# Three slots of the second preparation ahead of the first attention, and the first expert weights asked for ahead of the rows

**Profiler page.** The page is one execution under the profiler, slowest core; times in us unless marked ns, Lnnn a source line. Parts: engine busy times, 40 slices in busy tenths (PEclk is TensorE's granted clock), DMA queues, the critical chain, the costliest instruction groups (busy, mean ns, idle before and its releaser), DMA issues.

```text
span 1173.9 us, 15782 instructions
## 1 busy us (share of the span) xinstructions
PE 1072.4 (91%) x5314; PEld 782.5 (67%) x5315; DVE 641.5 (55%) x1094; ACT 545.9 (47%) x723; POOL 133.0 (11%) x102
## 2 busy tenths in 40 slices
PE   1767999999999799999899999999488999999997
PEld 1767666666676476677566676655377788778875
DVE  4884398698599489688688744455311111111111
ACT  6542576776685487587487454465100011011000
POOL 0000021011121112112112100000000000000000
PEclk9955699999999899999899999999789999999999
DMA  9854204404404501701700620292277545554553
GB/s 289 228 128 82 61 2 91 91 17 86 102 1 88 117 1 41 162 1 41 162 1 1 118 92 1 76 371 79 91 280 242 187 158 191 188 177 172 198 184 134
DMA packets 68325, 138.87 MB, mean 118 GB/s; under 512 B 4883, under 2 KB 53668, under 8 KB 67488
## 3 DMA queue, kind: packets, MB, share of 16 engines
q1 hardware_dynamic: 44592, 69.36, 24.7%
q10 hardware_dynamic: 20336, 59.21, 14.8%
q0 software_dynamic: 3328, 9.47, 2.1%
HBM read 98.55 MB, written 21.32 MB: 102 GB/s over the span
## 4 chain that ended last, share of the span: by engine, by line
PE 65%; DVE 21%; issue 6%; ACT 4%; DMA 3%; ACTq 0%; DVEq 0%; POOL 0%; SPq 0%; POOLq 0%
PE PB L1385 16%; PE PB L1398 13%; PE PB L1516 12%; PE PB L1505 12%; PE PB L1324 3%; PE PB L1339 3%; DVE ST L859 2%; DVE mw L1086 2%; PE PB L1303 2%; PE PB L1335 2%; DVE mt L1087 2%; DMA re_sb<-xs 1%; DVE tmp L853 1%; DVE ST L853 1%; PE PB L1354 1%
## 5 line engine op out<-in xcount | busy, mean ns | idle before, releaser
L1385 PE MATMUL PB<-xT,win_sb 128*128 128x384 f32 x768 | 272.9, 507 | 8.4 <-DVE mt L1089 8.4
L1398 PE MATMUL PB<-wout_sb,g_sb 128*128 128x392 f32 x768 | 269.8, 501 | 4.9 <-DVE g_sb L1097 4.9
L1385 PEld LDWEIGHTS PB<-xT,win_sb 128*128 128x128 f32 x768 | 147.2, 198 | 103.1 <-issue 13.1
L1398 PEld LDWEIGHTS PB<-wout_sb,g_sb 128*128 128x128 f32 x768 | 144.6, 194 | 102.2 <-DVE g_sb L1097 6.9
L1505 PEld LDWEIGHTS PB<-im_sb,win_sb 128*128 128x128 f32 x1344 | 156.0, 194 | 11.8 <-DMA win_sb<-w 4.7
L1505 PE MATMUL PB<-im_sb,win_sb 128*128 128x128 f32 x1344 | 156.3, 277 | 4.4 <-DMA win_sb<-w 4.4
L1516 PE MATMUL PB<-ST,tmp 128*128 x448 | 150.9, 491 | 0.0
L1516 PEld LDWEIGHTS PB<-ST,tmp 128*128 128x128 f32 x448 | 83.7, 192 | 52.9 <-issue 1.8
L1086 DVE SCALAR_TENSOR_TENSOR mw<-mw,coef,PB 128x768 f32<-128x768 f32 x64 | 64.5, 1007 | 98.5 <-ACT mt L586 98.5
L586 ACT ACTIVATE tmp<-PB 128x512 f32<-128x512 f32 x28 | 16.7, 597 | 208.7 <-PE PB L1505 208.7
L586 ACT ACTIVATE mw<-PB,coef 128x768 f32<-128x768 f32 x64 | 57.5, 899 | 111.9 <-PE PB L1385 111.2
(11 more groups left out here) (172 smaller groups left out, 1255.3 us busy)
## 6 DMA issues: line engine op xcount, KB each, us to landing
win_sb<-w ACTq DMA_DIRECT2D x30, 1536.0 KB, 6.3
xs<-k_sb SPq DMA_DIRECT2D x8, 1351.0 KB, 14.9
ST<-tmp SPq DMA_DIRECT2D x48, 193.5 KB, 5.1
ST<-tmp SPq DMA_DIRECT2D x48, 192.0 KB, 7.9
ST<-w ACTq DMA_DIRECT2D x4, 1536.0 KB, 9.6
ST<-w SPq DMA_DIRECT2D x4, 1536.0 KB, 10.1
re_sb<-xs ACTq DMA_DIRECT2D x29, 193.0 KB, 2.6
re_sb<-re_t SPq DMA_DIRECT2D x8, 576.0 KB, 5.2
```

The lines of the kernel that those rows point to most:

```text
L1385: ins = mm(H2[:, i % 2, :], win_sb[:, k, i * 128:(i + 1) * 128], xT[:, h, k, :], start=(k == 0), stop=(k == KT - 1))
L1398: ins = mm(PB[:, B_X2[t], 0:DM + E], g_sb[:, i % NG, t * 128:(t + 1) * 128], wout_sb[:, i, :], start=(i == 0), stop=(i == NF - 1))
```

**Starting point.**

- median of 3 runs: 1174.01 us (1172.53 to 1174.09)
- the profiled execution, its own time: 1175.69 us
- its span in the profile: 1173.9 us
- TensorE matmul busy: 1072.4 us (91%)
- VectorE (DVE) busy: 641.5 us (55%)
- ScalarE (ACT) busy: 545.9 us (47%)
- mean granted TensorE clock: 0.946 of full speed
- chain that ended last: PE 65%, DVE 21%, issue 6%, ACT 4%, DMA 3%

**Computes.**

```python
scale = np.minimum(mag, 0.999) / (mag + 1e-06)         # mag = |a|
for t in range(S):                                      # per head, 48 x 48 complex state
    S_re, S_im = ar * S_re - ai * S_im + kv, ar * S_im + ai * S_re
    y[:, :, t] = q . S_re
h = x @ w_in                                            # 384 -> 2048
g = (a0 + a1*h + a2*h**2 + a3*h**3) / (1 + |b0|*|h| + |b1|*h**2 + 1e-06)
x = g @ w_out
expert_idx = argmax(xn @ en.T / tau); gate_w = probs[expert_idx]
for e in range(8):                                      # 384 -> 1024 -> 384
    out[mask] = gate_w * (np.maximum(x[mask] @ w1[e], 0) @ w2[e])
```

**Patch.** The constant `AHEAD` goes from 2 to 3: in the first unit, DVE and ACT run three slots of the second unit's preparation ahead of the attention, and every later slot of it stands one slot of the attention earlier. At the start of the experts, ACT asks for the first tile's first weights before it waits for the scattered rows and asks for the rows; the second tile's first weights, and SyncE's later second weights, now wait for the first weights' landing instead of the rows'.

```diff
-    AHEAD = 2
+    AHEAD = 3
...
             sp.sem_inc(s_w2, NW2)
-            sp.wait_ge(s_xg, 16)
+            sp.wait_ge(s_w1[0], 16)
...
             n2 = tile_pairs(act)
+            load_first(0, 0)
             act.wait_ge(s_pw, 16 * E)
             act.wait_ge(s_sc, 16 * (NTOK // 128))
             load_rows(0)
-            load_first(0, 0)
-            act.wait_ge(s_xg, 16)
+            act.wait_ge(s_w1[0], 16)
             load_first(1, 1)
             act.wait_ge(s_tt, LEAD + 1)
             copy_rows_t()
```

**Outcome.** The kernel needs nearly the same time, 0.32% more.

The changed kernel takes 1176.64 us, the median of 20 runs (1174.27 to 1183.83), against 1173.91 us (20 runs, 1170.51 to 1176.98) for the kernel before. The ratio is 1.0032 with a 95% interval of 1.002 to 1.0045, so it is slower by about 3.8 us (2.3 to 5.3); the plain difference of the two medians, 2.7 us, lies in that range. The profiled execution took 1178.5 us, its span is 1176.7 us and its mean granted clock 0.948.

What follows compares the result with a forecast made beforehand. The prediction took TensorE's waits to reach the end, with the attention bounding the first stage. It summed 1174.0 + 5.6 (attention) - 1.6 (experts) = 1178.0 us, 8 in 10 between 1174.0 and 1181.0.

Steps and rivals of the forecast that it cites:

- Which limit ends the first attention's stage: Second unit's opening at 122.25 us: the first unit's last state update bounds it by some 5 us, not the stacking (116.69).
- Which masks are held up: First attention, DVE: moved preparation slides one slot forward and stands ahead of masks in the first and second chunks.
- the attention start as before: First unit: the slot moved ahead, about 3.4 us of DVE work, fits into the wait for the first stacking.
- the first chunk's second mask behind the minimum scans: First attention, first chunk: minimum scans of 2.95 us now precede this mask, about 2.6 us lost.
- the second chunk's second mask behind the four products: Second chunk: mask behind sine, sign work and four q and k products (1.36 us each), from 89.06 to 97.5, 8.4 later.
- Its size: End of the first attention: the last state update comes about 5.6 us later.
- The gain in the third chunk: First attention, third chunk: running free of preparation, it wins back about 2.8 us, net of the first copies.
- The gain at the start of the experts: Experts: weights issued about 842.2 land near 848.3; first product near 850.1 instead of 851.83, 1.7 us gained, most kept.
- transposes and copy take 1.5 more: Start of the experts: after the rows land, transposes and copy take 1.5 us, so the product starts near 850.1.
- The sum: Whole kernel: 1174.0 plus 5.6 lost in the attention minus 1.6 gained at the experts gives 1178.0 us.

**Why the prediction was right.**

**Which limit ends the first attention's stage: right.** The prediction said that the second unit is released by the first unit's last state update and not by the stacking, so a preparation that ends sooner gains nothing. Measured, the stacking lands 9.0 us sooner and the unit opens 4.2 us later, again released by the state update.

**Which masks are held up: right, and this is the main cause.** Each engine works in its written order, and one slot more ahead puts other work in front of the masks. The prediction had the attention start as before (its first mask ran at 67.75 us against 67.60) and named two masks: the first chunk's second mask behind the minimum scans, and the second chunk's second mask behind the four products. Measured, the first went from 70.46 to 72.96 us and the second from 89.06 to 96.25, with its input ready at 91.08 and TensorE idle for 5.91 us. With the constant alone the kernel took 1.004 of the time before (1.002 to 1.006). With only that second mask put back ahead of the products, and everything else as changed, it took 0.9999 (0.998 to 1.0018), and the second unit opened at 122.66 instead of 126.44. The order of this mask and the products is what made the kernel slower. The prediction did not name a copy on ScalarE, which the moved preparation also delayed: TensorE waited 4.69 us for it, and it is part of why the mask's input came 3.0 us later than before (91.08 against 88.07). It was as late with the mask put back, so it is not the main cause. The page "Perfetto Trace Analysis" of the Trainium skill (section "Tensor Engine Instruction (MATMUL, LD_WEIGHTS)") states that the vector engine is a strict FIFO; the trace agrees, by the 5.2 us between the mask's input and the mask.

**Its size: somewhat too large.** The forecast was 5.6 us later, measured 4.2. The term that was off is the second chunk's mask, followed to 97.5 us (8.4 later) and measured at 96.25 (7.2 later). The first chunk's 2.6 was 2.5 measured. The gain in the third chunk was put at about 2.8; the delay goes from 7.2 us at the second chunk's mask to 4.2 at the third chunk's last mask (109.16 before, 113.34 now), so 3.0 came back.

**The gain at the start of the experts: wrong.** The prediction had the first weights land sooner and the first product start 1.7 us sooner, with 1.6 kept. Measured, it starts 0.4 us later, counted from the plan's last step (11.25 us against 10.86). With the order of the weights alone changed, the kernel took 0.9999 of the time before (0.9982 to 1.0016) and the product started 11.3 us behind the plan. Counted from the plan's end, the product was forecast 8.9 us behind it and came 11.0 us behind it. The step that failed is "transposes and copy take 1.5 more": from the rows' sight to the product it took 2.65 us. The missing 1.15 us comes from TensorE's sequencer reading the loop count and the plan for the first tile and starting the loop. Before, this work had been hidden under the wait for the weights; now that the weights come first and the rows last, it is the wait. With these reads put ahead of the rows, the product started 1.2 us behind the rows' sight and 9.7 us behind the start of the plan's last step. The other 0.9 us are smaller: the weights left 1.46 us after the plan's last step ended, not 1.0; they took 6.4 us and not 6.1; and the rows were seen 0.5 us behind them, not 0.3.

**The sum.** The forecast was 1178.0 us, the median is 1176.64. The two errors lie in opposite directions: 1.4 us too much loss in the attention, and 1.6 us of gain at the experts that did not come, so the forecast total of 4.0 us stands beside 3.8 measured (2.3 to 5.3). That the total is so close is partly luck.

**What to carry to other kernels.**

When background work is interleaved with a critical chain on an engine that works in order, moving it one place earlier changes what stands in front of every later step of the chain. List, for each critical step, the background work that will precede it, and compare the end of that work with the time at which the step's input is ready; only then ask whether the background's earlier end is wanted at all. When two transfers change places, look also at what was hidden under the wait of the one that used to be last: here the reading of the loop count and the plan came out once that wait was gone.

**What the runs showed of the hardware.**

**The same feed-forward stage takes 5 us more or less.** From the windows view of the kernel before, then of the kernel with the constant alone changed, then of the kernel with the order of the weights alone changed, from the second unit's opening to the last (columns: stretch, its length, busy time and count of TensorE's matmuls, its weight loads, VectorE, ScalarE, GpSimd, granted clock, DMA share, GB/s):

```profile
122.30:670.10 547.80, 530.33 (x2424) 360.39 (x2425) 431.73 (x676) 375.32 (x478) 94.20 (x45) 0.96 0.30 61
```

```profile
126.30:669.10 542.80, 523.04 (x2424) 357.26 (x2424) 431.54 (x676) 374.85 (x478) 94.20 (x45) 0.97 0.30 61
```

```profile
122.30:666.70 544.40, 527.38 (x2423) 359.27 (x2424) 431.66 (x676) 375.20 (x478) 94.17 (x45) 0.97 0.30 61
```

The code of this stretch is the same in all of them, and VectorE and ScalarE are busy for the same time within half a microsecond. TensorE is busy 7.3 us less in the second at a granted clock of 0.97 against 0.96, and the stretch is 5.0 us shorter (542.8 against 547.8). The third starts at the same time as the first and has the same program up to the experts, and is still 3.4 us shorter, also at 0.97; the changed kernel's stretch took 546.8 us at 0.96, and the one with the reads moved 548.4 at 0.96. No run shows why the granted clock differs. The profiled execution with the constant alone changed had a span of 1173.5 us, below that of the kernel before, though its attention ended 4 us later. One profiled execution can't show an effect of 4 us by its total; the position of the second unit, which lies ahead of this stretch, agreed within 0.2 us in all three kernels that had the late mask (126.28, 126.36, 126.44 us).

**A small transfer issued behind a large one on the same queue was seen only after it.** The 193 KB of rows took 2.4 us from issue to sight when they went first, and 5.7 us when they went 1.16 us behind 1.5 MB of weights; they were seen 0.5 us after the weights had landed. The page "DMA: Bandwidth & Descriptors" of the Trainium skill (section "Queues, rings and completion order") states that on each DMA engine descriptors are consumed in ring order; the order of the two landings agrees with it in both kernels. No run put the two on different queues, so it isn't shown how much of the delay the shared queue makes and how much the shared bandwidth.

**The reading of the loop count and two plan values, with the loop's start, kept TensorE idle for 2.08 us before the first product.** The idle put down to "issue" was 2.08 us in the changed kernel, and 2.07 with the order of the weights alone; with the reads and the loop's start moved ahead of the rows it was 0.62 us, which is the wait for the copy.
